# Loading the third chunk of the first expert into a third buffer, with a shorter chain to the scatter

### Which function is being tuned?

```python
# x: (2304, 512) from attention; w1: (8, 512, 1024); w2: (8, 1024, 512)
logits = x @ w_gate + modality_bias[modality_id]
e_idx = np.argmax(logits, axis=1)
logits_s = logits - logits.max(-1, keepdims=True)
probs = np.exp(logits_s)
probs /= probs.sum(-1, keepdims=True) + 1e-09
gate_w = probs[np.arange(N), e_idx]
for e in range(E):
    mask = e_idx == e
    h = np.maximum(x[mask] @ w1[e], 0.0)
    out[mask] = gate_w[mask, None] * (h @ w2[e])
# then: h = (x @ m_w1) * (x @ m_w2) @ w3;  result = h @ w_out
```

### What was edited?

- Chunk 2 of the first expert is loaded into `stage_late` (an alias of the buffers of `hT_hi` and `hT_lo`, not in use yet) as soon as the tables are ready and chunk 1's high part is issued; before, its load waited for the first x tile and for chunk 0's low part. Its low part comes before the first relu instead of after the second split of x.
- The gate's additions, reciprocal and the expert's number are computed after the scatter (`gate_table`) instead of before it.
- In the first late row one part (instead of two) goes before `rows_and_logits`, and the ranks come after part 5 instead of after part 7. In the last late row one part moves from ahead of the first x tile's transposes, and one from ahead of the first product, to the next place.

```diff
--- before.py
+++ after.py
@@ -647,8 +647,9 @@
 
         @block.scalar
         def _(act):
-            def load_chunk(src, j, landed):
-                act.dma_start(stage[j].rearrange("p (c f) -> p c f", c=src.shape[-2]), src).then_inc(landed[j], 16)
+            def load_chunk(src, j, landed, buf=None):
+                buf = stage[j] if buf is None else buf
+                act.dma_start(buf.rearrange("p (c f) -> p c f", c=src.shape[-2]), src).then_inc(landed[j], 16)
 
             def expert_chunk(e, j):
                 if j < 2:
@@ -717,9 +718,9 @@
             def expert_of(n):
                 return act.value_load(tab_expert[0:1, ds(n, 1)], min_val=0, max_val=E - 1)
 
-            def split_chunk(n, side, j):
+            def split_chunk(n, side, j, buf=None):
                 act.wait_ge(stage_ld[j % 2], (n * 2 + (j // 2 + 1)) * 16)
-                act.activation(wall[:, ds(side + j * CH, CH)], stage[j % 2], ACT.Copy).then_inc(hi_done, 1)
+                act.activation(wall[:, ds(side + j * CH, CH)], stage[j % 2] if buf is None else buf, ACT.Copy).then_inc(hi_done, 1)
 
             def load_next(n, j):
 
@@ -756,13 +757,14 @@
             split_chunk(0, 0, 0)
             late_rows_out(FC - 4)
             split_chunk(0, 0, 1)
+            act.wait_ge(tables_ready, 1)
+            load_chunk(expert_chunk(expert_of(0), 2), 0, stage_ld, stage_late)
             late_rows_out(FC - 3)
             late_rows_out(FC - 2)
             act.wait_ge(x_ld[0], 16)
-            for j in range(2):
-                act.wait_ge(lo_done, j + 1)
-                load_chunk(expert_chunk(expert_of(0), j + 2), j, stage_ld)
-            split_chunk(0, 0, 2)
+            act.wait_ge(lo_done, 2)
+            load_chunk(expert_chunk(expert_of(0), 3), 1, stage_ld)
+            split_chunk(0, 0, 2, stage_late)
             late_rows_out(FC - 1)
             split_chunk(0, 0, 3)
             for j in range(2):
@@ -976,19 +978,16 @@
             link(dve.tensor_tensor(onehot, lg, each(top), ALU.is_equal))
             dve.tensor_tensor(lg, lg, each(top), ALU.subtract).then_inc(centred, 1)
 
+            x_rows = x_sb.rearrange("p i b w -> p (i b) w")
             link(dve.tensor_tensor(wt, onehot, over(eight, CB), ALU.mult))
-            link(dve.tensor_reduce(top, wt, AX_X, ALU.max))
-            link(dve.tensor_tensor(onehot, wt, each(top), ALU.is_equal))
+            link(dve.tensor_reduce(x_rows[:, :, DM + 1], wt, AX_X, ALU.max))
+            link(dve.tensor_tensor(onehot, wt, each(x_rows[:, :, DM + 1]), ALU.is_equal))
             link(dve.memset(onehot[TAIL:P, (QT - 1) * B:CB, :], 0.0))
             dve.tensor_copy(onehot_e, onehot.rearrange("p c e -> p e c")).then_inc(onehot_ready, 1)
 
             normalise(PAIRS - 1, 1)
-            x_rows = x_sb.rearrange("p i b w -> p (i b) w")
-            dve.tensor_scalar(x_rows[:, :, DM + 1], top, -1.0, float(E), ALU.mult, ALU.add)
             dve.wait_ge(exp_ready, 1)
-            link(dve.tensor_reduce(den, lg2, AX_X, ALU.add))
-            link(dve.tensor_scalar(den, den, 1e-9, None, ALU.add))
-            dve.reciprocal(x_rows[:, :, DM], den)
+            dve.tensor_reduce(x_rows[:, :, DM], lg2, AX_X, ALU.add)
 
             dve.wait_ge(ranks_psum, 1)
             dve.wait_ge(onehot_ready, 1)
@@ -1080,12 +1079,15 @@
             def first_expert_low(chunks):
                 for j in chunks:
                     dve.wait_ge(hi_done, j + 1)
-                    dve.tensor_tensor(wall[:, LO + j * CH:LO + (j + 1) * CH], stage[j % 2],
+                    dve.tensor_tensor(wall[:, LO + j * CH:LO + (j + 1) * CH], stage_late if j == 2 else stage[j % 2],
                                       wall[:, j * CH:(j + 1) * CH].bitcast(F32), ALU.subtract).then_inc(lo_done, 1)
 
 
             def gate_table():
                 dve.wait_ge(meta_ld, 16)
+                link(dve.tensor_scalar(meta[:, :, 0], meta[:, :, 0], 1e-9, None, ALU.add))
+                link(dve.reciprocal(meta[:, :, 0], meta[:, :, 0]))
+                link(dve.tensor_scalar(meta[:, :, 1], meta[:, :, 1], -1.0, float(E), ALU.mult, ALU.add))
                 link(dve.tensor_tensor(gmask, meta[:, :, 1:2].broadcast_to([P, NT, E + 1]), over(iota_e, NT), ALU.is_equal))
                 dve.tensor_copy(token_idx, meta[:, :, 2])
                 dve.tensor_tensor(gates, gmask, meta[:, :, 0:1].broadcast_to([P, NT, E + 1]), ALU.mult).then_inc(gates_ready, 1)
@@ -1136,9 +1138,9 @@
                                          ALU.mult, ALU.add).then_inc(y_added, 1)
 
             split_x(0)
+            first_expert_low(range(2, 3))
             relu_h(0)
             split_x(1)
-            first_expert_low(range(2, 3))
             split_hT(0)
             first_expert_low(range(3, 4))
             gate_table()
@@ -1360,15 +1362,16 @@
             transpose_prob(PAIRS - 1, 4)
             for i in range(2, QT):
                 prob_v(PAIRS - 1, None, 1, i)
-            late_times_wout(0, range(0, 2))
+            late_times_wout(0, range(0, 1))
             rows_and_logits(PAIRS - 1, HP - 1)
 
 
-            late_times_wout(0, range(2, FC))
+            late_times_wout(0, range(1, 6))
             pe.wait_ge(onehot_ready, 1)
             ohe = onehot_e.rearrange("p e c -> p (e c)")
             pe.matmul(bank[0][:, 0:E * CB], upper, ohe, start=True, stop=True)
             pe.matmul(bank[1][:, 0:E * CB], ones, ohe, start=True, stop=True).then_inc(ranks_psum, 1)
+            late_times_wout(0, range(6, FC))
             for g in range(1, FC - 1):
                 late_times_wout(g, range(FC))
 
@@ -1440,9 +1443,9 @@
                         ins.then_inc(later, each * skipped)
                 ins.then_inc(y_psum, 1 + skipped)
 
-            late_times_wout(FC - 1, range(0, 5))
+            late_times_wout(FC - 1, range(0, 4))
             transpose_sx(0, 0, 0)
-            late_times_wout(FC - 1, range(5, FC - 1))
+            late_times_wout(FC - 1, range(4, FC - 2))
             pe.wait_ge(tables_ready, 1)
             first_product(0)
             transpose_sx(1, 1, 0)
@@ -1463,7 +1466,7 @@
 
             def step(s, j, half):
                 if isinstance(s, int) and s == 0:
-                    late_times_wout(FC - 1, range(FC - 1, FC))
+                    late_times_wout(FC - 1, range(FC - 2, FC))
                     transpose_h(0)
                     first_product(1)
                     transpose_sx(2, j, half + 1)
```

### What did one profiled run look like?

One profiled execution on the slowest core, in us unless ns is written; L12 is line 12 of the kernel. 1 busy time (PEld: TensorE's weight loads), 2 busy tenths in 40 slices (PEclk: granted clock), 3 DMA queues, 4 the chain that ended last, 5 costly groups with the idle time before them and its releaser, 6 DMA issues.

```text
span 715.4 us, 14349 instructions
## 1 busy us (share of the span) xinstructions
PE 696.7 (97%) x4606; PEld 570.9 (80%) x4607; DVE 303.2 (42%) x806; ACT 191.8 (27%) x515; POOL 201.3 (28%) x222
## 2 busy tenths in 40 slices
PE   8999998999999999999999999999999999999995
PEld 5777786887788888888888898888888888888884
DVE  5888888854845444444445432112111211121110
ACT  5988988231230000000021231112012111201200
POOL 6565443375252000000055122222122212221221
PEclk9999999999999999999999999999999999999999
DMA  6574432497543000000013242001100200010001
GB/s 180 206 265 161 156 119 68 178 333 213 188 155 124 21 18 26 16 28 15 29 75 133 75 148 89 0 1 74 44 0 0 88 29 0 0 44 16 1 15 46
DMA packets 28883, 60.36 MB, mean 84 GB/s; under 512 B 7856, under 2 KB 8368, under 8 KB 28336
## 3 DMA queue, kind: packets, MB, share of 16 engines
q1 hardware_dynamic: 20304, 35.08, 14.8%
q10 hardware_dynamic: 5632, 15.34, 6.1%
q0 software_dynamic: 2912, 9.48, 3.5%
HBM read 44.12 MB, written 11.57 MB: 78 GB/s over the span
## 4 chain that ended last, share of the span: by engine, by line
PE 91%; ACT 3%; DVE 2%; issue 1%; DMA 1%; SPq 0%; POOL 0%; DVEq 0%; ACTq 0%; POOLq 0%
PE bank4and L1233 5%; PE bank0and L1233 5%; PE bank4and L1234 5%; PE bank4and L1235 5%; PE bank6and L1233 5%; PE bank0and L1234 5%; PE bank2and L1535 5%; PE bank2and L1536 5%; PE bank2and L1534 5%; PE bank0and L1235 5%; PE bank6and L1235 5%; PE bank6and L1234 5%; PE bank0and L1535 4%; PE bank0and L1536 4%; PE bank0and L1534 4%; PE bank2and L1241 4%
## 5 line engine op out<-in xcount | busy, mean ns | idle before, releaser
L592 POOL TENSOR_TENSOR wall<-stage,wall 128x2048 f32 (+1 forms) x8 | 36.8, 4604 | 178.7 <-ACT wall L788 150.8
L1206 DVE TENSOR_TENSOR ab_sb<-a_sb,bank2and 128x512 f32<-128x512 f32 x32 | 22.0, 688 | 152.3 <-PE bank2and L1536 152.3
L620 POOL TENSOR_TENSOR abT_lo<-ab_sb,abT_hi 128x512 fp32r<-128x512 f32 x32 | 41.0, 1281 | 134.3 <-ACT abT_hi L825 134.3
L678 ACT ACTIVATE prob<-neg_s,neg_max 128x256 f32<-128x256 f32 (+2 forms) x160 | 74.3, 472 | 3.5 <-DVE neg_max L918 3.5
L821 ACT ACTIVATE a_sb<-bank0and 128x512 f32<-128x512 f32 x32 | 19.1, 598 | 183.0 <-PE bank0and L1536 183.0
L1233 PE MATMUL bank0and<-wall,sx_hi 128*128 x152 | 61.2, 403 | 0.8 <-DVE sx_lo L1108 0.8
L1233 PE MATMUL bank4and<-wall,hT_hi 128*128 x152 | 59.5, 392 | 1.6 <-DVE hT_lo L1127 0.8
L1235 PE MATMUL bank0and<-wall,sx_lo 128*128 x152 | 59.4, 391 | 0.0
L1234 PE MATMUL bank0and<-wall,sx_hi 128*128 x152 | 59.3, 390 | 0.0
L1235 PE MATMUL bank4and<-wall,hT_lo 128*128 x152 | 59.2, 390 | 0.0
L1234 PE MATMUL bank4and<-wall,hT_hi 128*128 x152 | 59.2, 389 | 0.0
(11 more groups left out here) (259 smaller groups left out, 1452.3 us busy)
## 6 DMA issues: line engine op xcount, KB each, us to landing
stage<-in_moe_w ACTq DMA_DIRECT2D x12, 1024.0 KB, 5.4
x_cur<-x_sorted SPq DMA_DIRECT2D x28, 256.0 KB, 2.6
v_sb<-in_v SPq DMA_DIRECT2D x16, 320.0 KB, 3.8
qT<-in_q SPq DMA_DIRECT2D x14, 320.0 KB, 2.9
kT<-in_k SPq DMA_DIRECT2D x14, 320.0 KB, 3.5
row_landed<-in_moe_w SPq DMA_DIRECT2D x8, 512.0 KB, 4.9
y_cur<-y_sb SPq DMA_DIRECT2D x4, 1024.0 KB, 4.7
wout_sb<-in_moe_w_out SPq DMA_DIRECT2D x4, 512.0 KB, 6.2
```

The costliest lines, as they stand in the source:

```text
L592: return pool.tensor_tensor(wall[:, ds(lo_at, CH)], stage[j % 2], wall[:, ds(hi_at, CH)].bitcast(F32), ALU.subtract)
L620: pool.tensor_tensor(abT_lo[:, f, cols], ab_buffers(b, f)[1], abT_hi[:, f, cols].bitcast(F32), ALU.subtract).then_inc(ab_lo_done, 1)
L678: act.activation(prob[u][0:rows, 0:nk], neg_s[u % 5][0:rows, 0:nk], ACT.Exp, scale=-1.0, bias=neg_max[0:rows, u:u + 1], accum_out=rowsum[j ...
L1206: dve.tensor_tensor(ab, a, bank[2 + f % 2][:, 0:tiles_of(b) * P], ALU.mult).then_inc(ab_ready, 1)
```

### How long did it take before?

| what | us |
|---|---|
| time, median of 3 runs | 717.03 (716.97 to 717.83) |
| profiled execution, its own time | 717.16 |
| its span in the trace | 715.4 |
| TensorE busy | 696.7 (97%) |
| VectorE busy | 303.2 (42%) |
| ScalarE busy | 191.8 (27%) |
| GpSimd busy | 201.3 (28%) |
| TensorE busy from 140 to 164, of 24.00 | 24.00 |
| TensorE busy from 176 to 188, of 12.00 | 10.44 |
| TensorE busy from 188 to 260, of 72.00 | 72.00 |
| VectorE idle before the first expert's relu (line 1113, at 177.49) | 6.03 |
| VectorE on the way to the slots: lines 987, 990, 991 | 0.18, 0.47, 0.28 |
| copy of oT on ScalarE ends (lines 695, 696) | 126.3 |
| first scatter DMA starts, last one starts | 136.34, 161.62 |
| chunk of expert weights, 1 MB, issue to landing (median) | 5.4 |

### What did the forecast say?

TensorE was taken to bound the stretch, idle only at the handover to the first expert. The sum 2.0 - 0.15 - 0.35 = 1.5 us of gain gave 715.5 us, range 714.8 to 716.7.

### Faster or slower?

Slower: a run takes 0.80% more time than it did.

| what | before | after |
|---|---|---|
| time, median (range), us | 717.43 (716.72 to 719.39) | 723.53 (721.89 to 724.98) |
| ratio to before, 95% interval | | 1.0080 (1.0064 to 1.0096) |
| profiled execution, its own time | 717.16 | 724.94 |
| its span in the trace | 715.4 | 723.2 |
| mean granted clock of TensorE over the span | 0.996 | 0.988 |

The kernel became 0.8% slower, by about 5.7 us (0.0080 of 717.4), where 1.5 us of gain had been forecast. The last line is the stretch that the change acts on, by the starts of two matmuls in each trace (125.24 to 193.1 before, 126.66 to 200.96 after). Its 6.4 us hold some of the clock as well, which is told further down.

A forecast was written before the change was run, and what follows sets the result against it.

The forecast's parts named there:

- three idle times of TensorE: Handover from rows product to first expert: gaps before line 1421, the next first product and the second product.
- The gain of 2.0 us: At the handover to the first expert: about 2.3 us lost, less 0.3 us of the sx_lo wait that should stay.
- two short starts: TensorE's short start at each restart after a gap, counted with the three gaps into about 2.3 us lost.
- the shorter chain to the scatter: Three small operations off the scatter's chain, ranks two parts sooner: scatter and row load about 1.3 us earlier.
- The 0.15 us of wait for oT: Rows and logits come one part sooner and may wait some 0.15 us for oT.
- a wait of 0 to 0.8 us: First x tile, needed 0.69 us sooner, its load sharing DMA engines with the 1 MB chunk; 0.35 us in the sum.
- the way to the other side: Chunk load near 161 delays last scatters and x tile by 3 us or more: 718.5 us; chance of slower 0.07.
- nothing behind waits for anything that could absorb it: After the changed stretch: no later wait would swallow the summed gain of 1.5 us.

### Why was the prediction wrong?

The kernel was forecast 1.5 us faster, at 715.5 us, and took 723.53 against 717.43 us, 0.8% more. The main cause is the early load of chunk 2 into the third buffer, which sets two 1 MB loads beside small transfers that TensorE waits for: chunk 2 beside the last rows of the scatter, and the second expert's first chunk beside the third x tile. With the third buffer undone and the rest of the change kept, the kernel took 0.9977 of the time before; with the third buffer alone it took 1.0090.

**Right: what idles before, and that it goes.** The prediction counted three idle times of TensorE, 0.24, 0.53 and 0.79 us, and said that the first and the last would go and 0.3 us of the second stay. After the change the first is gone, the second measures 0.33, and there is no wait for the weights' low part; 1.11 us of another kind stand in that place, told below. The gain of 2.0 us was a little too large: 1.56 - 0.33 = 1.23 us of idle time went, and with two short starts of some 0.25 us (an estimate, 2.3 - 1.56 over three gaps) that makes 1.7 us, as the gap that stays keeps its short start.

**Right: the shorter chain to the scatter.** It was to bring the scatter and the first row load forward by about 1.3 us. With everything but the third buffer the first scatter started at 135.16 us against 136.34 and the row load was issued at 165.13 against 166.12, so 1.0 to 1.2 us, and 1.2 to 1.4 counted from the last transposes of the attention (123.82 against 123.64). The 0.15 us of wait for oT does not appear.

**Wrong, the step that failed: "I expect a wait of 0 to 0.8 us" for the first x tile, 0.35 us in the sum.** TensorE waited 2.45 us. The prediction reckoned with the chunk slowing the tile's own load, and gave the slowing of the scatter itself only to the way to the other side. It was the scatter that suffered; the tile's own load took 3.0 us, against 2.9 before. The 1 MB load is issued at 162.22 us, when the last scatter has not yet been written (162.61), and the rows land 6.26 us after the last descriptor write against 2.58 us. The tile is read from those rows, so its load cannot be issued before they have landed. With chunk 2 held back until the scatter had landed, the last rows took 2.82 us, the wait was 0.66 us, and the ratio fell from 1.0080 to 1.0044, about 2.6 us. The trace of before had the warning: the kernel already ran the DMA engines at 0.86 of their time from 140 to 165 us, and the scatter's rows were part of that load.

The Trainium skill, "DMA: Bandwidth & Descriptors", section "Issuing engines are not separate DMA queues", says that DMAs started by ScalarE, SyncE and GpSimd run on the same 16 DMA engines and interleave. This case's traces agree: a load on ScalarE's queue lengthened the tail of GpSimd's scatter from 2.58 to 6.26 us, and a later one the 256 KB load on SyncE's queue to 5.6 us.

**Missed altogether: "nothing behind waits for anything that could absorb it".** The low part of chunk 2 had a second reader. ScalarE waits for it before it loads the second expert's first chunk, and before the change that held this load back until 183.37 us, 2.3 us behind the load of the third x tile. With the low part done early, the first megabyte is issued at 184.89, ahead of the tile's load at 186.31. That load took 5.6 us, TensorE waited 1.20 us for it and stood for another 1.11 us ahead of the second product. The trace shows what it did there: its sequencer read two table values, which stand behind the tile's wait in the program and so began at 192.0, when the tile had landed (191.91); the product started at 193.71. With the second expert's loads held until the third tile had landed, the wait was gone, the same reads began at 190.5, under the first product, the issue time was 0.35 us, and the ratio 1.0034 instead of 1.0080, about 3.3 us. With both loads held the ratio is 1.0011 (0.9994 to 1.0029): the two collisions are the loss against the kernel before, as far as the interval can tell.

Even so the third buffer does not pay in any form that was run. With both loads held TensorE still waits 1.22 us for the first tile, whose load then takes 5.2 us beside chunk 2, and the kernel without the third buffer has the lowest ratio of all (0.9977).

**The rival had the first collision and not the second.** The strongest way to the other side was told as the chunk delaying the last scatters and the tile by 3 us or more, all paid by TensorE, for 718.5 us. The last rows landed 3.7 us later, of which TensorE paid 2.45, and that is one collision of two. A chance of 0.07 for slower was far too small, since the two loads were known to overlap and only their price was guessed.

**The clock took the rest, in part.** In the profiled execution of the kernel after TensorE's granted clock fell from 2.4 to 1.2 GHz behind the idle times near 192 us (slices of 1 us: busy time of TensorE and its weight loads, VectorE, ScalarE and GpSimd, then granted clock, DMA share, GB/s):

```profile
192.00:193.00 1.00, 0.60 (x4) 0.36 (x4) 0.57 (x2) 0.99 (x1) 0.00 (x0) 1.00 0.89 330
193.00:194.00 1.00, 0.29 (x1) 0.29 (x2) 0.97 (x2) 0.00 (x0) 0.66 (x1) 0.86 0.99 410
194.00:195.00 1.00, 1.00 (x3) 0.81 (x3) 0.06 (x1) 0.00 (x0) 1.00 (x1) 0.50 1.03 332
195.00:196.00 1.00, 1.00 (x3) 0.72 (x3) 0.00 (x0) 0.00 (x0) 1.00 (x1) 0.50 0.49 180
196.00:197.00 1.00, 1.00 (x4) 0.80 (x3) 0.00 (x0) 0.00 (x0) 1.00 (x1) 0.50 0.00 0
197.00:198.00 1.00, 1.00 (x6) 0.83 (x5) 0.00 (x0) 0.00 (x0) 0.89 (x1) 0.93 0.00 0
```

Matmuls started every 0.43 us instead of every 0.23; eight steps from 193.71 to 197.22 took 3.5 us where 1.8 would do, so some 1.7 us are lost. This is not in every execution: with chunk 2 held behind the scatter the profiled execution had idle times as long near 190 us (1.28 and 1.19 us), with the third buffer alone it had 0.70 and 1.10 us, and both kept the upper level. Two further stretches at half clock, near 13 to 20 us and 125 to 129 us, lie at the start and at the attention's end; both come and go between executions, that near 125 us also in the kernel with the third buffer alone, where it ends before anything that the edit touches. The part of the second that lies in the stretch of the table (from 126.66 on) costs about 1.1 us of its 6.4, an estimate from half the time at half clock. The two stretches may account for much of the spread of 3 to 5 us within each kernel, and for the distance between the two spans, 7.8 us, being larger than that of the medians.

What stays open: whether the two costs simply add was not measured to better than the intervals: 2.6 and 3.3 us singly, 4.9 us together (0.0069 of 717.4). How much of each is the wait and how much the clock behind it was not taken apart either, and a load of chunk 2 behind the first tile's own load was not tried.

### What carries over to other kernels?

Before a load is moved earlier, look at what the DMA engines carry at the new time and at who waits for that: here 1 MB of weights that was first read 12.7 us later (162.22 to 174.90) was put in front of the last rows of a scatter that everything waited for. Then list all readers of the semaphore that now comes earlier. A wait can be holding back a transfer that would be in the way, and when it goes, that transfer starts ahead of something urgent; with the large loads made to wait for the small urgent ones (`scattered`, `x_ld`), the ratio went from 1.0080 to 1.0011. And look at what the program has behind a wait: table reads that left 0.18 and 0.35 us of idle time when they began under a running product left 1.1 to 1.2 us when the engine had stopped ahead of them.

### What did the runs show of the hardware?

- The last rows of the scatter (four DMAs of 64 rows end it) land 2.6 to 2.8 us after the last descriptors are written, and 5.8 to 6.5 us after when a 1 MB load from another queue is issued 0.1 to 1.8 us before the last of these DMAs; the four traces without that overlap have the short tail, the three with it the long one.
- A 256 KB load of rows took 2.6 to 4.0 us in the kernel before (six loads between 166 and 195 us). The third tile's took 5.6 to 5.8 us in the three traces in which it was issued 1.4 us behind a 1 MB load of another queue, and 3.0 to 3.4 us in the four others. The first tile's took 4.6 and 5.2 us when issued 0.2 us behind such a load, and 2.9 to 3.0 us in the five others.
- From the start of the two table reads on TensorE's sequencer to the product behind them 1.7 to 1.9 us pass, in the five traces with the third buffer. 1.1 to 1.2 us of it stand idle when the reads begin after a wait, and 0.2 to 0.4 when they begin under a running product.
